# Layer 1 of the second batch pair divided by batch and mixed into 23 chunks of layer 2

## What was changed

Rows of the second pair become units of one batch where that is possible: two neighbouring blocks of batch 2, two more, then the fifth block of batches 2 and 3 together, then the same two of batch 3. Chunks 16 to 23 need units up to 7, chunks 24 on need unit 9. Slots 0 to 22 run before the first chunk, 11 are dealt out over the next 15 chunks and 8 over the 8 chunks behind. The thirds of a chunk stand in a row in `hidden` and in ScalarE's `relu`, with slots behind them. `u` is now written in place over `x_nat`; token sums, mixed rows and moments have slot numbers of their own, mostly earlier; the statistics and GpSimd's results have three buffers. PSUM banks are dealt out anew: hidden chunks have three banks where they had two, and a unit's transposes share bank 2 with the hidden rows of layer 1 from unit 6 on. A unit of one batch is written to `x2` in three pieces where a row took two.

```diff
+UNITS = [[(side, b, r) for side in range(2) for b in range(BP)] for r in range(NJ)]
+for b_, j_ in ((2, 0), (2, 2), (2, 4), (3, 0), (3, 2)):
+    UNITS.append([(side, b_, j_ + k_) for side in range(2) for k_ in range(2)] if j_ < NJ - 1
+                 else [(side, b_ + k_, j_) for side in range(2) for k_ in range(2)])
...
+ROWS_OF = [1 + max((b // BP) * NJ + j for _, b, j in unit) for unit in UNITS]
+X2_WRITES = [3 if unit[0][1] == unit[1][1] else 2 for unit in UNITS]
+
+SUMS_AT = {3: 3, 7: 4, 9: 5, 11: 6, 13: 7, 15: 8, 18: 9}
+MIXED_AT = {0: 2, 4: 3, 8: 4, 10: 5, 12: 6, 14: 7, 16: 8, 19: 9}
+MOMENTS_AT = {1: 2, 5: 3, 9: 4, 13: 5, 17: 6, 20: 7, 22: 8, 25: 9}
+
+LAST_UNIT = {0: 4, 2 * C2: 7, 3 * C2: 9}
+PACES = ((0, 23), (30, 34), (46, 42))
...
-        mv = room(TQ, 2, 2 * BP, 2)
+        mv = room(TQ, 3, 2 * BP, 2)
...
         def bank_turned(r):
-            return 1 if r <= NJ else 0
+            return 1 if r <= NJ else 2
...
         def bank_p(n):
-            return 3 + n % 2 if n < NT * NI // 2 else (n - NT * NI // 2 + 3) % 5
+            return (0, 3, 4)[n % 3] if n < NT * MIXED_CHUNKS else (0, 3, 4, 1, 2)[(n - NT * MIXED_CHUNKS) % 5]
...
-        FIRST_SLOTS = NC1 // 2 + 4
-        ALL_SLOTS = NC1 + 2
+        FIRST_SLOTS = PACES[0][1]
+        MIXED_CHUNKS = PACES[-1][0] // 2
...
         def slots_before(place):
-            more = (ALL_SLOTS - FIRST_SLOTS) * place
-            return min(ALL_SLOTS, FIRST_SLOTS + -(-more // (2 * MIX_STEPS)))
+            for (p0, n0), (p1, n1) in zip(PACES, PACES[1:]):
+                if place <= p1:
+                    return n0 + -(-(n1 - n0) * (place - p0) // (p1 - p0))
+            return NC1 + 2
+
+        def normalised(unit):
+            return [x_nat[:, b, side * NJ + j, :] for side, b, j in UNITS[unit]]
...
+        def token_views(x2, r):
+            for side in range(2):
+                turned = ps[:, bank_x2(r), side * BP * TQ:(side + 1) * BP * TQ]
+                (_, b0, j0), (_, b1, j1) = UNITS[r][side * BP:(side + 1) * BP]
+                if b0 != b1:
+                    rows, (_, columns) = token_range(j0, side)
+                    yield turned.rearrange("p (b t) -> p b t", t=TQ)[:, :, rows], x2[:, b0:b1 + 1, columns]
+                elif side == 1:
+                    for k in range(2):
+                        rows, (_, columns) = token_range(j0 + k, side)
+                        yield turned[:, k * TQ + rows.start:k * TQ + rows.stop], x2[:, b0, columns]
+                else:
+                    first, step = (1, 1) if j0 in LOW else (1 + S // 2, -1)
+                    yield (turned.rearrange("p (j t) -> p t j", t=TQ),
+                           x2[:, b0, first:first + step * 2 * TQ:step].rearrange("p (t j) -> p t j", j=2))
...
             for r in range(NR):
-                y = rstd[:, r % 2, :]
+                y = rstd[:, r % 3, :]
...
             def hidden(i, t):
...
-                if i % (BP * C2) == 0 and t == 0:
-                    pe.wait_ge(x2hi_ready, 2 * NJ * (i // (BP * C2) + 1))
-                    pe.wait_ge(x2lo_ready, 2 * NJ * (i // (BP * C2) + 1))
+                if i in LAST_UNIT and t == 0:
+                    pe.wait_ge(x2hi_ready, written(LAST_UNIT[i]))
+                    pe.wait_ge(x2lo_ready, written(LAST_UNIT[i]))
...
-                    hidden(i, 0)
-                    hidden(i, 1)
+                    for t in range(NT):
+                        hidden(i, t)
                 for n in slots_a(i):
                     slot(n)
-                if i < NI:
-                    hidden(i, 2)
                 for n in projects(i):
                     project(n)
...
             def relu(i):
                 for t in range(NT):
                     n = NT * i + t
-                    if t == 2:
-                        for m in slots_a(i):
-                            slot(m)
...
-                if r >= 4:
-                    dve.wait_ge(w2_done, C1 * (r - 4) + 1)
                 for side in range(2):
                     for half_ in range(2):
-                        dve.tensor_tensor(u[:, r % 4, side, :, half_ * 64:half_ * 64 + 64],
-                                          x_nat[:, q * BP:(q + 1) * BP, side * NJ + j, half_ * 64:half_ * 64 + 64],
-                                          spec[:, side ^ half_, :, half_:half_ + 64], ALU.add).then_inc(u_ready, 1)
+                        x = x_nat[:, q * BP:(q + 1) * BP, side * NJ + j, half_ * 64:half_ * 64 + 64]
+                        dve.tensor_tensor(x, x, spec[:, side ^ half_, :, half_:half_ + 64], ALU.add).then_inc(u_ready, 1)
...
             def slot(n):
                 r, c = divmod(n, C1)
                 if n < NC1 and has_low(n):
                     hidden_low(n)
-                if c == 0 and r + 2 < NR:
-                    mixed_rows(r + 2)
+                if n in MIXED_AT:
+                    mixed_rows(MIXED_AT[n])
                 if c == 1 and r >= NJ:
                     mixed_low(r - 1)
-                if c == 1 and r + 2 < NR:
-                    moments(r + 2)
+                if n in MOMENTS_AT:
+                    moments(MOMENTS_AT[n])
                 if c == 2 and 1 <= r < NJ:
                     mixed_low(r - 1)
-                if c == 3 and r + 1 < NR:
+                if c == (3 if r < NJ else 2) and r + 1 < NR:
                     normed_low(r + 1)
```

More of the change, by code:

```diff
@@ L74 @@
 LOW_UNTIL = NC1 // 2 + 2
-MIX_STEPS = 15
+UNITS = [[(side, b, r) for side in range(2) for b in range(BP)] for r in range(NJ)]
+for b_, j_ in ((2, 0), (2, 2), (2, 4), (3, 0), (3, 2)):
+    UNITS.append([(side, b_, j_ + k_) for side in range(2) for k_ in range(2)] if j_ < NJ - 1
+                 else [(side, b_ + k_, j_) for side in range(2) for k_ in range(2)])
+assert sorted(t for unit in UNITS for t in unit) == [(s_, b_, j_) for s_ in range(2) for b_ in range(B) for j_ in range(NJ)]
+ROWS_OF = [1 + max((b // BP) * NJ + j for _, b, j in unit) for unit in UNITS]
[5 more added lines that the diff above has]
+PACES = ((0, 23), (30, 34), (46, 42))
 HIDDENS = 5
@@ L151, in build @@
         used[0] = 0
-        u = room(TQ, 4, 2, BP, DM)
-        un = room(TQ, 2, BP, DM)
+        un = room(TQ, 2 * BP, DM)
         sine = room(TQ, BP, L)
@@ L160, in build @@
         negmean = room(TQ, 2 * BP)
-        rstd = room(TQ, 2, 2 * BP)
-        shift = room(TQ, 2, 2 * BP)
+        rstd = room(TQ, 3, 2 * BP)
+        shift = room(TQ, 3, 2 * BP)
         h1 = room(128, 3, G1)
@@ L237, in build @@
             bank_of["folded", B - 1, n] = bank_of["spectra", B - 1, n] = (5, 7)[n]
-        FIRST_SLOTS = NC1 // 2 + 4
-        ALL_SLOTS = NC1 + 2
+        FIRST_SLOTS = PACES[0][1]
+        MIXED_CHUNKS = PACES[-1][0] // 2
+        assert PACES[-1][1] == NC1 + 2
         def has_low(n):
@@ L251, in products, with written @@
             return i + 1 if i < SPLIT_FROM else SPLIT_FROM + NT * (i - SPLIT_FROM) + t + 1
+        def written(unit):
+            return sum(X2_WRITES[:unit + 1])
         def projected(i):
@@ L333, in _ @@
                     pool.wait_ge(rstd_ready, r)
-                if r >= 2:
-                    pool.wait_ge(un_ready, 2 * BP * (r - 1))
-                pool.tensor_scalar(vare, mv[:, r % 2, :, 1], EPS, 1.0, ALU.add, ALU.mult).then_inc(pow_step, 1)
+                if r >= 3:
+                    pool.wait_ge(un_ready, 2 * BP * (r - 2))
+                pool.tensor_scalar(vare, mv[:, r % 3, :, 1], EPS, 1.0, ALU.add, ALU.mult).then_inc(pow_step, 1)
                 pool.wait_ge(pow_step, step + 1)
                 pool.tensor_tensor(y, vare, half[:], ALU.pow).then_inc(pow_step, 1)
-                pool.tensor_scalar(negmean, mv[:, r % 2, :, 0], -1.0, None, ALU.mult)
+                pool.tensor_scalar(negmean, mv[:, r % 3, :, 0], -1.0, None, ALU.mult)
                 pool.wait_ge(pow_step, step + 2)
@@ L349, in _ @@
                 pool.wait_ge(pow_step, step + 6)
-                pool.tensor_tensor(shift[:, r % 2, :], negmean, y, ALU.mult).then_inc(rstd_ready, 1)
+                pool.tensor_tensor(shift[:, r % 3, :], negmean, y, ALU.mult).then_inc(rstd_ready, 1)
         @block.tensor
@@ L473, in normed_transposes @@
                 claim(bank, (unhi_ready, r + 1), (unlo_ready, r + 1))
[L474 to L478, removed]
+                for m in range(2 * BP):
+                    mm = pe.transpose(ps[:, bank, m * TQ:(m + 1) * TQ], un[:, m, :], ident[0:TQ, 0:TQ])
                 mm.then_inc(ut_done, 1)
@@ L496, in down @@
                 if c == 0:
-                    claim(bank, (x2hi_ready, 2 * (r + 1)), (x2lo_ready, 2 * (r + 1)))
-                    for m in range(2 * BP):
-                        pe.matmul(ps[:, bank, m * TQ:(m + 1) * TQ], u[:, r % 4, m // BP, m % BP, :], ident[0:TQ, 0:TQ],
+                    claim(bank, (x2hi_ready, written(r)), (x2lo_ready, written(r)))
+                    for m, u in enumerate(normalised(r)):
+                        pe.matmul(ps[:, bank, m * TQ:(m + 1) * TQ], u, ident[0:TQ, 0:TQ],
```

(45 more changed lines are left out.)

## The computation

```python
# attention with a product feature map of two 8-wide sketches (batch 4, heads 4, seq 1088, head_dim 32)
phi(x) = outer(S1 x, S2 x)                     # 64 features
attn = (phi(q) @ (phi(k)^T v)) / (phi(q) . sum(phi(k)) + 1e-6)
# layer 1: x is attn as (4, 1088, 128)
u  = x + real(fft(fft(x, axis=1), axis=2))
un = (u - mean(u)) / sqrt(var(u) + 1e-6)       # over the 128 channels
x2 = u + relu(un @ w_ch1) @ w_ch2              # 128 -> 512 -> 128
# layer 2
h = relu(x2 @ w_in)                            # 128 -> 1024
conv_out[s] = sum_k conv_w[k] * h[s + k - 1]   # along the sequence, 3 taps, each channel by itself
out = (h * sigmoid(conv_out)) @ w_out          # 1024 -> 128
```

## Baseline

| | before |
|---|---|
| time, median of 3 runs | 285.07 us (285.04 to 285.19) |
| profiled execution | 284.65 us, span 282.8 us |
| TensorE (PE) busy | 256.7 us, 91% |
| VectorE (DVE) busy | 219.0 us, 77% |
| ScalarE (ACT) busy | 187.3 us, 66% |
| GpSimd (POOL) busy | 37.9 us, 13% |
| granted TensorE clock, mean | 0.982 |

### Its profile

One profiled execution on the slowest core, in us unless ns is written; L12 is line 12 of the kernel. 1 busy time (PEld: TensorE's weight loads), 2 busy tenths in 40 slices (PEclk: granted clock), 3 DMA queues, 4 the chain that ended last, 5 costly groups with the idle time before them and its releaser, 6 DMA issues.

```text
span 282.8 us, 4304 instructions
## 1 busy us (share of the span) xinstructions
PE 256.7 (91%) x1524; PEld 214.3 (76%) x1524; DVE 219.0 (77%) x384; ACT 187.3 (66%) x353; POOL 37.9 (13%) x90
## 2 busy tenths in 40 slices
PE   8999999997999999797878589989999999999956
PEld 7999999897999888686656357767677787777623
DVE  0846869977877888628769737958599999999993
ACT  2432427235365666568599549777899899999933
POOL 0000000006033333215408600000000000000000
PEclk9999999999799999999999959999999999999999
DMA  6949510300000000000000000000100010001002
GB/s 206 386 164 414 172 71 0 90 1 2 0 0 3 0 1 2 1 2 1 0 0 0 2 0 0 0 3 0 73 6 2 0 79 0 1 3 79 0 0 79
DMA packets 4341, 13.04 MB, mean 46 GB/s; under 512 B 736, under 2 KB 1504, under 8 KB 4320
## 3 DMA queue, kind: packets, MB, share of 16 engines
q1 hardware_dynamic: 4320, 12.77, 12.4%
HBM read 10.54 MB, written 2.23 MB: 45 GB/s over the span
## 4 chain that ended last, share of the span: by engine, by line
DVE 25%; PE 15%; ACT 6%; POOL 4%; issue 1%; POOLq 0%; DVEq 0%
DVE arena L979 8%; DVE arena L972 8%; DVE arena L967 8%; PE ps L547 7%; PE ps L508 2%; PE ps L465 2%; ACT arena L758 2%; PE ps L466 2%; PE ps L467 1%; ACT arena L745 1%; ACT arena L670 1%; POOL arena L346 1%; PE ps L458 1%; ACT arena L753 1%; POOL arena L338 1%
## 5 line engine op out<-in xcount | busy, mean ns | idle before, releaser
L547 PE MATMUL ps<-arena,wout 128*128 128x364 f32 (+1 forms) x192 | 65.6, 481 | 3.5 <-DVE arena L979 3.3
L547 PEld LDWEIGHTS ps<-arena,wout 128*128 128x128 f32 x192 | 36.3, 194 | 22.2 <-DVE arena L979 5.8
L465 PE MATMUL ps<-x2hi,wlo 128*128 128x364 f32 x96 | 42.9, 447 | 11.1 <-ACT arena L745 11.0
L745 ACT ACTIVATE arena<-ps 128x364 f32<-128x364 f32 x96 | 40.8, 471 | 8.0 <-PE ps L467 7.8
L967 DVE SCALAR_TENSOR_TENSOR arena<-arena,taps 128x1088 f32<-128x1088 f32 x32 | 43.2, 1350 | 3.2 <-ACT arena L753 3.2
L979 DVE TENSOR_TENSOR arena<-arena 128x1088 f32<-128x1088 f32 (+2 forms) x36 | 41.5, 1166 | 4.2 <-ACT arena L758 4.2
L972 DVE SCALAR_TENSOR_TENSOR arena<-arena,taps 128x1088 f32<-128x1088 f32 x32 | 43.3, 1352 | 0.1
L753 ACT ACTIVATE arena<-arena,taps 128x1088 f32<-128x1088 f32 x32 | 38.5, 1203 | 1.0
L758 ACT ACTIVATE arena<-arena 128x1088 f32<-128x1088 f32 x32 | 35.3, 1102 | 4.6 <-DVE arena L972 4.6
L465 PEld LDWEIGHTS ps<-x2hi,wlo 128*128 128x128 f32 x96 | 18.1, 189 | 19.7 <-ACT arena L745 16.0
L467 PE MATMUL ps<-x2hi,whi 128*128 128x364 f32 x96 | 31.6, 330 | 0.0
(11 more groups left out here) (81 smaller groups left out, 458.9 us busy)
## 6 DMA issues: line engine op xcount, KB each, us to landing
arena<-v_d SPq DMA_DIRECT2D x4, 594.0 KB, 4.2
arena<-qT_d SPq DMA_DIRECT2D x3, 545.0 KB, 6.6
arena<-kT_d SPq DMA_DIRECT2D x3, 544.5 KB, 5.7
out_d<-arena SPq DMA_DIRECT2D x3, 544.0 KB, 2.7
cos_t<-cos_d SPq DMA_DIRECT2D x1, 926.5 KB, 5.7
sin_t<-sin_d SPq DMA_DIRECT2D x1, 926.5 KB, 7.5
arena<-qT_d SPq DMA_DIRECT2D x2, 272.5 KB, 4.4
wraw<-w_d SPq DMA_DIRECT2D x2, 256.0 KB, 5.3
```

The lines of the kernel that those rows point to most:

```text
L465: pe.matmul(out, lo, rhi, start=first, stop=False)
L547: pe.matmul(ps[:, OUT_BANK + t, 0:z - a], wout[:, c, :], gate[:, i % GATES, a:z], start=(c == 0), stop=(c == C2 - 1)).then_inc(wout_done, 1)
L745: act.activation(h2[:, i % HIDDENS, t * TT:(t + 1) * TT], ps[:, bank_p(n), 0:TT], ACT.Relu).then_inc(h2_ready, 1)
```

## Measured

New time over old: 0.9631, so faster.

The changed kernel takes 274.31 us (median; 273.39 to 275.92) against 285.06 (284.86 to 285.19) before, in interleaved runs: ratio 0.9631, 95% interval 0.9597 to 0.9666. The profiled execution took 274.38 us, its span is 272.6.

A forecast was written before the change was run, and what follows sets the result against it. TensorE bounds the stretch mixed with layer 1, VectorE the last, with one stall of some 8.8 us between, taken away. Terms 66.9 + 39.0 + 33.6 + 8.6 = 148.1 give span 272.1, 274 as measured; plus 2: 276 us, between 271.5 and 281.

The forecast's parts named there:

- The unit costs: From layer 2's first chunk: TensorE 3.33 us a chunk, 1.32 a slot (about 1.54 with transposes); VectorE about 3.73 a chunk.
- the sum: From the first layer 2 chunk to the end: 66.9 + 39.0 + 33.6 + 8.6 = 148.1 us, giving a 272.1 us span.
- The 2 us that were added for waits left over: Waits from the bank shared by transposes and hidden rows, and from three-way writes of batches 2 and 3: 2 us added.
- The term for the stall: GpSimd's 1/sqrt chain, 149.0 to 160.7 us, delays ScalarE, stops TensorE and halves its clock until about 169: some 8.8 us.
- The step that gave the stall to the early moments: Moments of rows 8 and 9 at slots 22 and 25, not 25 and 29, with three buffers, remove the 8.8 us stall.
- the 1.6 for the pace: Mixed stretch: 11 slots over the first 15 chunks and 8 over the next 8 use VectorE's slack; 1.6 us booked.
- The step that left the PSUM banks out: Mixed stretch: the sum counted chunks, slots, the stall and the end, with no term for a third bank for layer 2's thirds.
- The strongest rival: Shared transpose bank makes TensorE wait some 1.5 us in most of 19 slots, dropping its clock: about 288 us; slower 0.07.

## Looking back

### Why the prediction was right, and where its reasons were not

- **The main cause.** The changed kernel took 274.3 us where 285.1 were measured before, because TensorE, which is the bound while layer 1 is mixed into layer 2, waits far less there: its waits for ScalarE's ReLUs of layer 2 fell from 11.0 us to 3.3, it was idle 6.5 us less over the span and, with fewer matmuls at the lower level of its clock, busy 3.7 less at the same work. The largest of these waits stood between chunks 6 and 7. The last of GpSimd's chains (1/sqrt of row 9) ended at 160.7 us, 2.3 us after ScalarE wanted it: its eight small operations, 2.8 us when VectorE leaves them alone, took 11.7 beside VectorE's taps and products. ScalarE works in order, so the ReLUs of layer 2 behind it came late; TensorE, with two PSUM banks for them, stood 4.2 us and then ran at the lower of its two clock levels, 1.2 in place of 2.4 GHz, until about 169 us (granted clock 0.50 from 163.7 to 169.2).
- **What takes the gain away again.** With the slots put back into the first 15 chunks (close slots), the moments put back late and the third bank taken away, the changed kernel took 286.6 us: all of the 10.8 us are gone and 1.5 more. The first two together cost 4.6 of that, the bank another 7.7. This holds with the rest of the change in place; another mixture, told at the end of this list, took 278.0 with two banks, so none of the three is needed for all of the gain.
- **The unit costs** of the sum were right: 3.33 us of TensorE for a chunk, 1.32 for a slot, 3.73 of VectorE for a chunk are found again after. They put the start of the last nine chunks at 229.9 us, and 230.4 is found (264.0 less nine times 3.73). The sum gave 272.1 for the span, 272.6 was measured. The 2 us that were added for waits left over were hardly there.
- **The term for the stall was too large, and that the total fits is in part luck.** The sum gave 8.8 us to one stall. By the trace, TensorE's stop of 4.2 and half of the 5.5 us at the lower clock make some 6.9 of them, an estimate. In the kernel before, the moments of the last rows one slot earlier, and nothing else, took the wait for GpSimd away and gave 3.0 us (282.1), 5.1 between the first chunk and the last. So the late chain is between a quarter and a half of the 10.8 us. The 8.8 is near all that the kernel before lost over its unit costs from 124 us on (158.8 measured, 149.7 at unit costs); the change took nearly all of that away, but by more than the one remedy that the sum named.
- **The step that gave the stall to the early moments was wrong.** With the moments put back late in the changed kernel, it took 274.4 us, as with them early; with the slots put back into the first 15 chunks and the moments early, 275.0. Only both together brought a wait for GpSimd back, and then 278.9 us. Either edit is enough, and the two of them are worth 4.6 us, not the 8.8 that the sum booked for the stall and the 1.6 for the pace.
- **The step that left the PSUM banks out was the other miss.** The sum has no term for the third bank of layer 2's thirds. Taken away alone, it cost 20.0 us (294.3), and 7.7 with close slots and late moments; in the latter run ScalarE did not wait for GpSimd at all in the mixed stretch, and TensorE lost its time in ten waits for ReLUs of at most 2.1 us. These are prices with a chunk's thirds in a row: with close slots and two banks, putting the last third behind the slots took the time from 284.5 to 278.0, while with three banks and the slower pace the same edit cost 1.1. Row of thirds and third bank belong together. What a third bank alone would give the kernel before was not tried.
- **Whether the third bank shields TensorE from a late chain is not shown.** With close slots, late moments and three banks ScalarE waited twice for GpSimd. After the 1.9 us TensorE kept its clock and stopped only at 170.4, for 1.05 us (busy 12.0 us of the 12 from 158 to 170, before 7.8). After the 2.1 us, which ended at 143.7, it stood 2.2 us and then ran at the lower clock level (granted clock 0.76 from 144 to 151). No run has a late chain with two banks and all else equal.
- **The slow step is not the stall alone.** From the start of chunk 6 on VectorE to that of chunk 7 the kernel before needed 12.4 us and the changed one 3.7. Without the wait for GpSimd the kernel before still needed 8.4, and the changed kernel with close slots, early moments and no such wait 7.2. And the chunks that take the slots later give back 10.8 of the 21.0 us of lead that the changed kernel has at chunk 14.
- **The strongest rival fell.** It was that TensorE waits for VectorE in most slots, since the transposes and the hidden rows share a bank. No wait of TensorE for `unlo` is found from 118 to 235 us, and one of 1.1 us for ScalarE in that bank; with close slots the waits of the transposes for ScalarE came to 1.6 us (early moments) and 2.7 (late). The three-piece writes of batches 2 and 3 show no wait of TensorE either.
- **What stays open.** The rest of the gain is not divided further. The pieces do not add up, since each hides the waits of the next: the sums and mixed rows moved ahead gave nothing (2.1 us faster with them back and rows of a pair, at two banks). A kernel with two banks, split thirds, close slots, late moments and late sums took 278.0; what parts it from the kernel before is the bank of the transposes, `u` in place, the third statistics buffer, `unlo` one slot earlier, the start one slot earlier and the banks of the last chunks. By its trace 5.1 of those 6.9 us came between chunks 6 and 7, where GpSimd's chain took 8.0 us from the same start in place of 11.7 and ended before it was wanted. Which of those pieces moved VectorE's operations so that it did was not tried.

### What to carry to other kernels

When a sum over unit costs leaves a remainder, look at all the waits that could make it before giving it to the longest one: here nine waits for ReLUs came to 11.0 us, and the longest was 4.2. Count the PSUM banks between TensorE and the engine that empties them, together with how many matmul groups stand in a row; neither had a price of its own. The small GpSimd operations had no fixed duration beside a VectorE that reads two SBUF operands (5.1 to 12.8 us for the same eight, 2.8 without); give such a chain slack by starting it early or by pacing the work between it and its reader. Where a change has two remedies for one stall, neither can be priced alone by undoing it: undo both.

### What the runs showed of the hardware

- The same eight GpSimd operations on 109x4 elements took 2.8 us before layer 2, and 5.1, 8.0, 11.7, 12.8 us in kernels where they ran beside VectorE's taps and products. From the same start (149.0 us) one schedule gave 8.0 and another 11.7.
- After a stop of 4.2 us (before), of 2.5 us (after, at 137 us) and of 2.2 us (close slots and late moments, at 146.7) TensorE's matmuls of 0.17 us took 0.30 or more for about 5, 3.2 and 3.5 us; the granted clock from 163.7 to 169.2 us before was 0.50. A wait of 1.8 us, in the kernel before with the moments one slot earlier, was followed by matmuls of 0.17 us.
- With three matmul groups in a row, two PSUM banks in place of three cost 20.0 us (274.3 to 294.3), in mutual waits of TensorE and ScalarE of 16.5 and 15.5 us and a granted clock of 0.85 in place of 0.95 from 124 to 158 us.
